# A two-layer Strassen-Winograd MLP behind a gated scan: the third pair's gates moved by one step, and two VectorE operations of the second step swapped

### What does this kernel compute?

```python
# x, f_logit: (1, 6080, 256); w_in: (256, 2048), w_out: (2048, 256), twice
f = lower_bound + (1 - lower_bound) * sigmoid(f_logit)
h_t = f_t * h_(t-1) + (1 - f_t) * x_t            # scan over the 6080 tokens
a = leaky_relu(h @ w_in1, 0.01) @ w_out1          # first MLP
out = elu(a @ w_in2) @ w_out2                     # second MLP
```

### What does the change do?

In pair r = 1 alone, ScalarE's two tanh operations and VectorE's first forget move from `extra(0)` to `extra(1)`. There VectorE has the first forget, the first scan input and the second forget in a row. In the other pairs the gates stay at p = 0. In step 1 alone, VectorE does `split_w(0)`, the low part of the wide block pair (128x1024) of step 0, ahead of `add11(1)`, the sum of block 11 of step 1. No operation is added or left out.

```diff
@@ ScalarE, extra(s)
                 if r + 1 < PAIRS:
-                    if p == 0:
+                    if p == (1 if r == 1 else 0):
                         tanh(r + 1, 0)
                         tanh(r + 1, 1)
@@ VectorE, step(s), before = s - 1
                     leaky_21(before)
-                add11(s)
+                if before != 0:
+                    add11(s)
                 if before >= 0:
                     split_w(before)
+                if before == 0:
+                    add11(s)
                 if before >= LEAKY_STEPS:
                     act21(before)
```

### What does the profiler show before the change?

One profiled execution on the slowest core, in us unless ns is written; L12 is line 12 of the kernel. 1 busy time (PEld: TensorE's weight loads), 2 busy tenths in 40 slices (PEclk: granted clock), 3 DMA queues, 4 the chain that ended last, 5 costly groups with the idle time before them and its releaser, 6 DMA issues.

```text
span 1023.5 us, 12494 instructions
## 1 busy us (share of the span) xinstructions
PE 1013.6 (99%) x4374; PEld 817.9 (80%) x4374; DVE 860.6 (84%) x1122; ACT 615.2 (60%) x949; POOL 54.9 (5%) x69
## 2 busy tenths in 40 slices
PE   9999999999999999999999999999999999999998
PEld 5888788788788788878888888888888888888886
DVE  7798888888788788889889888888888888888785
ACT  5655545545545644556676767666666767666664
POOL 0242110000000000022300000000000000000000
PEclk9999999999999999999999999999999999999999
DMA  5403100200300200103130110020011011001001
GB/s 199 146 21 103 60 1 6 118 1 1 123 1 1 90 34 1 58 14 103 42 114 1 42 39 1 1 82 1 1 42 42 1 42 42 0 1 42 1 1 41
DMA packets 24830, 42.41 MB, mean 41 GB/s; under 512 B 2240, under 2 KB 13504, under 8 KB 24768
## 3 DMA queue, kind: packets, MB, share of 16 engines
q1 hardware_dynamic: 24192, 41.36, 11.7%
q10 hardware_dynamic: 576, 0.26, 0.1%
HBM read 29.16 MB, written 12.45 MB: 41 GB/s over the span
## 4 chain that ended last, share of the span: by engine, by line
PE 95%; DVE 3%; ACT 1%; issue 1%; ACTq 0%; DVEq 0%
PE y_ps L1073 17%; PE y_ps L1075 17%; PE y_ps L1074 17%; PE a_ps L1064 8%; PE a_ps L1066 8%; PE a_ps L1065 8%; PE c_ps L1064 4%; PE c_ps L1066 4%; PE c_ps L1065 4%; PE b_ps L1066 2%; PE b_ps L1064 2%; PE b_ps L1065 2%; PE a_ps L1095 1%; PE a_ps L1097 1%; PE a_ps L1096 1%
## 5 line engine op out<-in xcount | busy, mean ns | idle before, releaser
L1073 PE MATMUL y_ps<-g_hi,w_out_hi 128*128 128x512 f32 (+1 forms) x760 | 299.6, 394 | 2.7 <-DVE g_lo L865 1.2
L1075 PE MATMUL y_ps<-g_hi,w_out_lo 128*128 128x512 f32 (+1 forms) x760 | 298.1, 392 | 0.0
L1074 PE MATMUL y_ps<-g_lo,w_out_hi 128*128 128x512 f32 (+1 forms) x760 | 298.0, 392 | 0.0
L1073 PEld LDWEIGHTS y_ps<-g_hi,w_out_hi 128*128 128x128 f32 x760 | 142.8, 188 | 39.5 <-DVE g_lo L865 4.2
L1075 PEld LDWEIGHTS y_ps<-g_hi,w_out_lo 128*128 128x128 f32 x760 | 142.9, 188 | 32.4
L1074 PEld LDWEIGHTS y_ps<-g_lo,w_out_hi 128*128 128x128 f32 x760 | 142.9, 188 | 31.6
L523 ACT CAST g_hi<-e 128x1024 fp32r<-128x1024 f32 (+1 forms) x87 | 91.0, 1046 | 106.6 <-DVE e L846 105.3
L1064 PE MATMUL a_ps<-x_hi,w_in_hi 128*128 128x512 f32 (+1 forms) x352 | 138.6, 394 | 1.7 <-ACT c L463 1.3
L1066 PE MATMUL a_ps<-x_hi,w_in_lo 128*128 128x512 f32 (+1 forms) x352 | 138.5, 394 | 0.0
L1065 PE MATMUL a_ps<-x_lo,w_in_hi 128*128 128x512 f32 (+1 forms) x352 | 138.4, 393 | 0.0
L865 DVE TENSOR_TENSOR g_lo<-e,g_hi 128x1024 fp32r<-128x1024 f32 (+1 forms) x87 | 105.8, 1216 | 5.8 <-ACT g_hi L523 1.2
(11 more groups left out here) (110 smaller groups left out, 1529.1 us busy)
## 6 DMA issues: line engine op xcount, KB each, us to landing
f_in<-f_logitT SPq DMA_DIRECT2D x10, 512.0 KB, 4.8
x_in<-xT SPq DMA_DIRECT2D x10, 512.0 KB, 6.3
mid<-result SPq DMA_DIRECT2D x10, 512.0 KB, 3.5
x_in<-mid SPq DMA_DIRECT2D x5, 1024.0 KB, 5.1
outT<-result SPq DMA_DIRECT2D x9, 512.0 KB, 2.7
w_in_raw<-w_in SPq DMA_DIRECT2D x32, 128.0 KB, 2.6
result<-w_out SPq DMA_DIRECT2D x8, 256.0 KB, 4.3
w_out_raw<-w_out SPq DMA_DIRECT2D x8, 256.0 KB, 2.8
```

Source lines behind the costliest of these rows:

```text
L1073: nc.tensor.matmul(out, w_out_hi[:, p, at], hi, start=(p == 0 and j == 0), stop=False)
L1074: nc.tensor.matmul(out, w_out_hi[:, p, at], lo, start=False, stop=False)
L1075: last = nc.tensor.matmul(out, w_out_lo[:, p, at], hi, start=False, stop=(p == H - 1 and j == 1))
```

### What were the times without the change?

| what | value |
| --- | --- |
| time, median of 3 runs (lowest, highest) | 1026.64 us (1026.28, 1026.70) |
| the profiled execution: its own span | 1023.5 us |
| PE busy, share of the span | 1013.6 us, 99% |
| DVE busy | 860.6 us, 84% |
| ACT busy | 615.2 us, 60% |
| POOL busy | 54.9 us, 5% |
| chain that ended last: PE, DVE, ACT | 95%, 3%, 1% |
| granted TensorE clock | 9 (of 9) in all 40 slices |
| tanh of a gate, L428, 128x1024, median of one | 1.06 us on ACT |
| forget of a gate, L733, 128x1024, median of one | 0.81 us on DVE |
| scan input, L743, 128x1024, median of one | 1.22 us on DVE |
| POOL, four sums of weight blocks in step 1 | from 107.09 to 110.87 us |
| DVE, three 128x512 operations from 107.87 to 110.56 us | 0.94, 0.95 and 0.95 us, elsewhere 0.69 |
| PE idle in front of a matmul, all waits after 111 us | 1.1 us in 3 waits |

### What did the forecast say?

TensorE, busy for 99% of the span, was taken to bound the kernel; 1.52 us and 1.0 us won in step 1's gaps, 2.5 us in sum, less 0.1 us for the gates, gave 1024.2 us, range 1023.6 to 1025.6.

### Faster or slower?

Change in run time: -0.26%.

| | before | after |
| --- | --- | --- |
| time, median (lowest to highest) of 7 runs | 1026.98 us (1026.28 to 1028.31) | 1024.68 us (1023.64 to 1025.58) |
| the profiled execution: its time, its span | 1026.64 us, 1023.5 us | 1023.96 us, 1022.0 us |
| PE busy | 1013.6 us, 99% | 1013.8 us, 99% |
| DVE busy | 860.6 us | 860.8 us |
| ACT busy | 615.2 us | 615.5 us |

The ratio of the times is 0.9974, with a 95% interval from 0.9965 to 0.9984, so the kernel became about 2.7 us faster (1.6 to 3.6); the two medians of the table are 2.3 us apart. The engines do the same work. From here on "the length of a step" is the distance on TensorE's timeline between the first matmul into `b_ps` of one step and that of the next; 45 matmuls 0.232 us apart make 10.44 us. (The end of step 1 was put at 114.15 us ahead of the prediction.

What follows compares the result with a forecast made beforehand.

Steps and rivals of the forecast that it cites:

- the first wait: TensorE's gap in step 1 at 106.03 us, for ScalarE's snapshot: 1.41 us late plus 0.11, predicted to go whole, 1.52 us.
- the second: TensorE's gap in step 1 at 108.01 us, for the wide low part: 1.0 of 1.3 us predicted won.
- the gates' cost in step 1: VectorE gets 0.81 us more in step 1; step 2's wide low part 0.1 to 0.4 us late, 0.1 us taken.
- The way to the other side: VectorE stays behind, wide low parts of steps 2 to 7 some 0.6 us late: 1027.7 us; no separate chance given.

### Why was the prediction right?

**What made the kernel faster.** TensorE is busy for 99% of the span, and the kernel before made it wait twice in step 1, 1.41 and 1.18 us late and 0.11 us more at each restart. At the end of step 0 two tanh of 2.0 us together stood in ScalarE's list ahead of what the others needed next: the snapshot (ScalarE's copy of step 1's first product out of PSUM, behind which TensorE may add the next product onto it) and the high part of the wide block pair. The first wait was for that snapshot, the second for the wide low part, which VectorE makes from the high part and which stood behind the sum of block 11 besides. With the gates alone moved by one step, the first wait was gone whole, but of the second only 0.45 of 1.18 us went, for TensorE now came there earlier too; the swap on VectorE took 0.54 us more off the second. Step 1 on TensorE went from 13.24 to 10.76 us, which is 2.48 us of the 2.7 measured (1.6 to 3.6 by the ratio; the medians are 2.3 us apart).

**The size of the sum.** The prediction took 1.52 us for the first wait and 1.0 of 1.3 us for the second, 2.5 us in all, with 0.2 us of wait and 0.1 of restart left, and 0.1 us off for the gates' cost in step 1: 1024.2 us, for 1024.68 measured. Left were 0.19 and 0.11 us. It came out so closely because it was a sum of starts and durations read from one queue: everything behind the tanh moves by what they took, up to the moment at which TensorE gets there by itself. With the gates moved alone step 1 took 11.33 us, with the swap alone 12.66 us, so the gates bring 1.9 us and the swap 0.6. With only one tanh moved it took 11.64 us. That the timed number agrees as well is in part luck: the sum leaves out a fall of the clock that costs the kernel before about 0.7 us on average (below), and the start-up, step 25 and steps 42 to 47 differ by 0.5 to 0.8 us each between the two traces.

**That it was ScalarE's time.** The forget moved to step 1, with the tanh left, won nothing beyond the swap. Two casts of the same length in the tanh's place brought step 1 back to 12.65 us. Each cast added to the kernel before made the first wait 0.93 to 0.95 us longer. The tanh behind the wide high part, but still ahead of the snapshot, won nothing either: what counts is all that another engine waits for in ScalarE's list, not only the operation whose result is late.

**What the gates cost in step 1.** The prediction feared 0.1 to 0.4 us in step 2 from 0.81 us more on VectorE, and took 0.1. Step 2 lost 0.04 us at most (10.49 for 10.45 us, with all matmuls at their full pace): VectorE began it 0.7 us later against TensorE than before and had caught up by step 3. The fear itself had ground: with the first wait left whole and the forget moved, step 2 took 10.61 and 10.62 us in two kernels, its wide low part late. Step 3 was 0.22 us longer in the trace after, because one of GpSimd's sums of weight blocks lengthened the wide low part from 1.22 to 1.47 us; with these sums cut short the 0.22 us were gone. But the kernel before shows the same in its second profile (1.48 us, and step 3 in 10.71 us) and not in its first. Which it is hangs on whether the low part starts up to 0.04 us behind the sum, or 0.06 us and more. So this 0.22 us is not shown to be a price of the change, and of the 0.1 us that the prediction took off, the traces show 0.04 us or less in step 2.

**The way to the other side.** VectorE staying behind, with 0.6 us of wait in each later step, did not happen: in step 3 VectorE began 1.61 us behind TensorE's first matmul, against 1.64 us before the change.

**What the prediction did not see.** In half of the profiles that had the first wait whole or longer, the granted clock fell to half behind the second wait and cost another 1.3 to 1.6 us; the kernel before itself did so in its second profile (step 1 in 14.79 us) and not in its first (13.24 us). With the first wait gone or at most 0.4 us it never fell, in six profiles. The mean clocks of the timed runs agree: 44 of 94 runs of the kernel before are at 0.998 or less and 1.4 us longer by the median than the other 50, and none of the 49 runs of the six kernels with the first wait gone or at most 0.4 us is. That gives the change a further gain of about 0.7 us on average (an estimate: 44 of 94 times 1.4 us), beside the 2.48 us of step 1. It is a likely part of why 2.7 us were timed, but the timing can't show it by itself, for 2.3 us (the medians) to 3.6 us (the end of the interval) would all fit.

**Left open.** The distance of matmuls in full stretches has two values close together, which no wait in the profile explains: in steps 43 to 47 (480 columns) 0.218 or 0.220 us, worth 0.5 us, and in some stretches of steps with 512 columns 0.232 or 0.233 us. All five profiles of kernels with VectorE's two operations in the old order had the shorter one in steps 43 to 47, of the nine with the swap or more three had it. So the change may have part in it, and the runs do not tell what sets it.

### What carries over to other kernels?

When an engine waits, look at what stands ahead in the releaser's list, not only at the releaser: two operations whose result nobody needed soon, in front of copies that two engines waited for, cost 1.9 us here, and moving them by one step cost TensorE no more than 0.04 us in the next step. In an in-order list, put first what has its input first and is needed first: with the wide low part ahead of its neighbours the last 0.3 us of wait in step 1 went, with no new wait. And count what an idle TensorE may bring with it: two waits of 1.4 and 1.2 us close together were in about half of the executions (44 of 94) followed by matmuls at half the clock, and that cost another 1.4 us. Last, profile the kernel before twice ahead of putting a small new wait down to a change: the 0.22 us of step 3, and up to 0.9 us of step 25, came and went in one and the same kernel or with and without the change.

### What did the runs show of the hardware?

The granted clock can fall within a kernel that keeps TensorE busy for 99%: after two waits (1.24 and 1.01 us idle, three matmuls between them) it was 0.51 from 108.5 to 112 us, that is 1.2 GHz for nearly all of it, with 0.43 us from start to start instead of 0.23, and 1.00 again from 112 us on. The same kernel, with the same waits, kept 1.00 in another execution. So one profile of such a kernel may show or miss 1.5 us; by the mean clocks of the timed runs it happened in 44 of 94.

GpSimd's small sums (128x128) lengthen VectorE's operations from SBUF to SBUF, from 0.69 to 0.95 us and from 1.22 to 1.47 us, and not those that read PSUM. They cost TensorE 0.22 us only where the lengthened one was the operation it waited for. Which of the two is lengthened goes by who starts first: a wide low part that started 0.01 to 0.04 us behind a sum still took 1.22 us, and the sum 2.75 to 2.79 us; one that started 0.06 us behind it took 1.48 us, and the sum 0.46 us.
